# Another split of the second products' matmuls over the gaps between the first products

## The chip, the cores and the metric

The kernel runs on one core of a Trainium2 chip. What is measured is the time of one execution on the device, in microseconds (us), and the median of several executions. A trace of one more execution, taken by the hardware profiler, gives the rows below. A core has engines that run side by side and meet by semaphores: TensorE (PE in the rows, PEld for its weight loads), VectorE (DVE), ScalarE (ACT), GpSimd (POOL) and SyncE (SP), which issues the DMAs.

## The reference

Linear attention over 32 heads is followed by two feed-forward layers on 2304 tokens. The change lies in the two layers:

```python
def _moe_ref(x, w1, w2, w3, w_out):        # x: 2304 x 512, w1, w2: 512 x 1024
    a = x @ w1
    b = x @ w2
    h = a * b @ w3                         # w3: 1024 x 1024
    return (h @ w_out).astype(np.float32)  # w_out: 1024 x 512

def _moe2_ref(x, w_in, w_out):             # w_in: 512 x 2048, w_out: 2048 x 512
    h = x @ w_in
    r = np.maximum(h, 0.0)
    g = r * r
    return (g @ w_out).astype(np.float32)
```

All inputs and outputs are float32.

## The kernel before

**Stages.** The first 245 us are the attention, in which the product w3 @ w_out is also formed, so that the first layer needs one second product only. The rest is `feed_forward`: three blocks of 768 tokens (`SUPERS`) in each layer, and for each of them eight units of 256 hidden columns (`UNITS`). That makes 48 units; 0 to 23 are the first layer (`PHASE` is 24), 24 to 47 the second.

**Precision.** Every operand is split into a high and a low part, and a product is the sum of three (`TERMS`: high by high, high by low, low by high). ScalarE makes the high parts, VectorE the low ones.

**First products.** A unit's product with the first weights is done by Strassen's scheme in Winograd's form: seven products of blocks in place of eight, named in the order of their running P1, P2, P6, P5, P7, P4, P3. `product(u, i)` issues six matmuls of 128x384 for each (line 861). P1, P6, P7 and P4 accumulate in one bank (`y_bank`), P2, P5 and P3 in another (`z_bank`). Between them the other engines take the partial sums out, and each product waits for what it must find or overwrite (lines 840 to 856):
- P6 waits for s1 (ScalarE's copy of `y_bank` behind P1), P7 for s2 (behind P6), P4 for s3 (behind P7); the copies are line 941
- P5 waits for c11 (VectorE adds s1 and `z_bank` behind P2, line 1052), P3 for c22 (s3 and `z_bank` behind P5), P2 of the next unit for c12 (s2 and `z_bank` behind P3)
- P1 of the next unit waits until `y_bank` has been read behind P4: in the first layer by VectorE, which multiplies into c11 (line 1109), in the second by ScalarE's relu into r21 (line 1031)

The results are multiplied or squared, split by ScalarE (`part_hi`, line 948) and VectorE (`part_lo`, line 1061) and stand in `pg` as operands of the second product.

**Second products.** A first-layer unit has 24 matmuls of the second product (`y_piece`, line 883): twelve wide ones of 512 columns and twelve narrow ones of 256, in the order three wide, six narrow, six wide, six narrow, three wide. A second-layer unit has 36, all wide (`o_piece`, line 905). They add up in six banks over the eight units of a block of tokens. Its first matmul waits for all low parts of its unit (`pg_lo`).

**The order of TensorE's work.** It is written out by hand. Behind each first product of unit u, `fill` issues some second-product matmuls: of unit u - 1 behind P6, P5, P7, P4 and P3, and of unit u - 2 behind P1 and P2. How many is told by two tables of cuts, `y_cuts` for first-layer and `o_cuts` for second-layer units, whose differences are the numbers behind P6, P5, P7, P4, P3, P1, P2. So a gap between two first products is filled with work that needs nothing of them, while the other engines work on the bank just finished. Behind the last unit 8 + 36 second-product matmuls stand in a row.

The other engines work through lists of their own in `feed_forward`. ScalarE also splits the weights of the next unit (`w_hi`), token blocks (`x_hi`) and copies finished accumulator banks out (`copy_acc`, behind P7 in the first unit of a new block and behind P1 in the second one); VectorE makes the low parts to these (`w_lo`, line 187; `x_lo`). GpSimd forms sums of weight and token blocks.

Of the kernel before, what the change touches and what calls it, by code (L numbers as in the profile page):

```python
# [725 lines left out]
def feed_forward(nc, wu_dram, wo_dram, x_dram, r_dram, y_dram, out, wprod, ff):  # L726

    with ExitStack() as ctx:
# [101 lines left out]
        def _(pe):  # L830
# [86 lines left out]


            behind = (P6, P5, P7, P4, P3, P1, P2)
            y_cuts = (0, 3, 6, 12, 15, 18, 21, 24)  # L920
            o_cuts = (0, 5, 10, 18, 23, 28, 32, 36)

            def fill(u, i):
                k = behind.index(i)
# [273 lines left out]
```

## Time and profile before

| | us |
|---|---|
| median of 3 executions | 915.22 |
| lowest and highest of them | 914.06, 917.04 |
| the profiled execution | 916.32 |
| its span, first to last instruction | 914.5 |
| TensorE matmuls busy | 890.8 |
| VectorE busy | 582.7 |
| ScalarE busy | 409.4 |
| GpSimd busy | 221.2 |

The busy time of an engine is the time in which at least one of its instructions runs. Matmuls are pipelined: one is recorded as lasting 0.28 to 0.40 us while the next starts 0.12 to 0.23 us after it. So what a row of matmuls costs is read from the start of its first to the start of what follows, never from their lengths. A wait of TensorE appears as idle time in front of a matmul or of its weight load, with the instruction that ended it.

### The profile page before, as it was taken

To read this page: it belongs to the slowest core of one execution; us is meant where nothing else is said; L and a number is where in the kernel's file an instruction comes from. 1 tells how busy PE (TensorE), PEld (TensorE's weight loads), DVE (VectorE), ACT (ScalarE), POOL (GpSimd) and SP (SyncE) were. 2 spreads that over 40 slices of the span, in tenths; PEclk is the share of its full clock that TensorE was granted. 3 is DMA by queue.
4 is the path that set the end of the run, shared out by engine and by line. 5 is a ranking of instruction groups with operands and counts; after the bars stand their busy time and mean duration, and the time that the engine had idled before them with its cause. 6 is when DMAs were issued, how large, how long until landed. Compare 5 with 4: busy or idle time off the path is not lost. (4 is left out here: it accounts for less than half of the span.)

```text
span 914.5 us, 15609 instructions
## 1 busy us (share of the span) xinstructions
PE 890.8 (97%) x6032; PEld 796.8 (87%) x6032; DVE 582.7 (64%) x732; ACT 409.4 (45%) x675; POOL 221.2 (24%) x222
## 2 busy tenths in 40 slices
PE   6899999999889999999999999999999999999998
PEld 6778788888679999999999998989888988989887
DVE  3555555455576666566757688876787776766652
ACT  3545444444633444334533463544544444634333
POOL 0100000000554324432433225332162313113100
PEclk9999999999999999999999999999999999999999
DMA  5535434445241114211231234121223212141201
GB/s 184 159 99 160 133 112 149 136 118 172 88 141 47 48 46 142 90 48 47 99 131 47 70 115 143 65 93 47 111 97 131 77 52 87 47 139 69 70 23 70
DMA packets 62023, 89.19 MB, mean 98 GB/s; under 512 B 29840, under 2 KB 40464, under 8 KB 61200
## 3 DMA queue, kind: packets, MB, share of 16 engines
q1 hardware_dynamic: 61968, 88.45, 29.3%
q8 instruction: 35, 0.57, 0.3%
q14 instruction: 20, 0.16, 0.1%
HBM read 74.13 MB, written 14.30 MB: 97 GB/s over the span
## 5 line engine op out<-in xcount | busy, mean ns | idle before, releaser
L861 PE MATMUL banks<-xc,wc 128*128 128x384 f32 x2016 | 411.4, 339 | 6.1 <-DVE c L1052 2.7
L861 PEld LDWEIGHTS banks<-xc,wc 128*128 128x128 f32 x2016 | 360.0, 188 | 30.4 <-issue 5.5
L941 ACT COPY s<-banks 128x384 f32<-128x384 f32 x144 | 69.2, 481 | 235.9 <-PE banks L861 235.8
L156 POOL TENSOR_TENSOR w_raw<-w_raw 128x256 f32<-128x256 f32 x48 | 36.9, 769 | 440.1 <-DMA w_raw<-in_w_units 440.1
L1052 DVE TENSOR_TENSOR c<-s,banks 128x384 f32<-128x384 f32 x144 | 79.6, 553 | 95.9 <-PE banks L861 59.5
L187 DVE TENSOR_TENSOR wc<-w_raw,wc 128x1024 fp32r<-128x1024 f32 x96 | 117.3, 1230 | 23.1 <-ACT wc L181 23.1
L1061 DVE TENSOR_TENSOR pg<-c,pg 128x384 fp32r<-128x384 f32 x120 | 91.5, 767 | 44.2 <-ACT pg L948 43.4
L905 PE MATMUL banks<-wprod_hi,pg 128*128 128x512 f32 x432 | 113.0, 393 | 0.0
L905 PE MATMUL banks<-wprod_lo,pg 128*128 128x512 f32 x432 | 112.2, 393 | 0.0
L948 ACT CAST pg<-c 128x384 fp32r<-128x384 f32 x120 | 61.9, 515 | 95.2 <-DVE c L1109 55.8
L883 PE MATMUL banks<-pg,wprod_hi 128*128 128x256 f32 (+1 forms) x384 | 97.7, 338 | 1.6 <-DVE pg L1061 1.6
L905 PEld LDWEIGHTS banks<-wprod_lo,pg 128*128 128x128 f32 x432 | 80.0, 188 | 12.2
L181 ACT CAST wc<-w_raw 128x1024 fp32r<-128x1024 f32 x96 | 90.6, 946 | 0.0
L905 PEld LDWEIGHTS banks<-wprod_hi,pg 128*128 128x128 f32 x432 | 79.9, 187 | 12.0
L883 PEld LDWEIGHTS banks<-pg,wprod_hi 128*128 128x128 f32 x384 | 67.9, 188 | 2.4 <-DVE pg L1061 2.4
L476 PEld LDWEIGHTS ps_kv<-vs,ek 128*128 128x128 f32 x512 | 62.1, 198 | 3.6 <-issue 3.6
L883 PE MATMUL banks<-pg,wprod_lo 128*128 128x512 f32 x192 | 65.2, 340 | 0.0
L476 PE MATMUL ps_kv<-vs,ek 128*128 128x65 f32 x512 | 64.8, 281 | 0.0
L202 POOL TENSOR_TENSOR x_sum<-x_raw 128x768 f32<-128x768 f32 x6 | 11.4, 1895 | 184.9 <-DMA x_raw<-x_raw_dram 184.9
L161 POOL TENSOR_TENSOR w_raw<-w_raw 128x256 f32<-128x256 f32 x48 | 49.6, 1033 | 0.0
L1056 DVE SCALAR_TENSOR_TENSOR c<-c 128x384 f32<-128x384 f32 x72 | 47.8, 664 | 2.5
L559 PE MATMUL ps_w<-wout,w 128*128 128x512 f32 x192 | 48.4, 401 | 0.0
(64 smaller groups left out, 922.1 us busy)
## 6 DMA issues: line engine op xcount, KB each, us to landing
w_raw<-in_w_units SPq DMA_DIRECT2D x48, 384.0 KB, 3.9
wo_raw<-in_w_out SPq DMA_DIRECT2D x24, 512.0 KB, 3.5
w_raw<-in_w_units SPq DMA_DIRECT2D x48, 128.0 KB, 3.9
k_raw<-in_kT SPq DMA_DIRECT2D x16, 320.0 KB, 3.1
q_raw<-in_qT SPq DMA_DIRECT2D x16, 320.0 KB, 4.1
stage<-r_dram SPq DMA_DIRECT2D x32, 144.0 KB, 3.0
x_raw_dram<-stage SPq DMA_DIRECT2D x16, 288.0 KB, 3.3
x_raw<-x_raw_dram SPq DMA_DIRECT2D x3, 1536.0 KB, 6.7
```

Of the source, the lines that this page charges most:

```text
L161: pool.tensor_tensor(s4, a12, s2, ALU.subtract).then_inc(ff.s4_made, 1)
L181: act.copy(hi, raw).then_inc(ff.wc_hi, 1)
L187: dve.tensor_tensor(lo, raw, hi.bitcast(F32), ALU.subtract).then_inc(ff.wc_lo, 1)
L476: pe.matmul(ps_kv_v[:, sign, h, :], ek[:, sign, CHUNKS * h + c, :], vs[s][:, c, h, :], start=(c == 0 and h == 0 and sign == 0), stop=False ...
L559: last = pe.matmul(ps_w[:, :], w3[:, a, k * P:(k + 1) * P], wout[:, b, k * D_MODEL:(k + 1) * D_MODEL], start=(i == 0 and k == 0), stop=(i ...
L861: last = pe.matmul(bank, ff.wc[u % 2][:, w, i, k * P:(k + 1) * P], x[:, a, k, :], start=(i in (P1, P2, P5) and t == 0 and k == 0), stop=(t ...
L883: last = pe.matmul(acc[b][:, cols], wprod[w][:, j * D_MODEL + n * P:j * D_MODEL + (n + 1) * P], pg[u % 2][:, a, 0, tokens], start=(j == 0 ...
L905: last = pe.matmul(acc[c], pg[u % 2][:, a, f, c * P:(c + 1) * P], wo[u % 2][:, w, f * D_MODEL:(f + 1) * D_MODEL], start=(j == 0 and m == 0 ...
L941: act.copy(out[:, :], y_bank).then_inc(copied, 1)
L948: act.copy(pg[u % 2][:, HI, f, half * TB:(half + 1) * TB], raw[:, :]).then_inc(pg_hi, 1)
L1052: dve.tensor_tensor(out[:, :], {P2: s1, P5: s3, P3: s2}[i][:, :], z_bank, ALU.add).then_inc(done, 1)
L1061: dve.tensor_tensor(pg[u % 2][:, LO, f, cols], raw[:, :], pg[u % 2][:, HI, f, cols].bitcast(F32), ALU.subtract).then_inc(pg_lo, 1)
```

## The change

Two tables of numbers are other ones. Nothing else differs.

```diff
             behind = (P6, P5, P7, P4, P3, P1, P2)
-            y_cuts = (0, 3, 6, 12, 15, 18, 21, 24)
-            o_cuts = (0, 5, 10, 18, 23, 28, 32, 36)
+            y_cuts = (0, 4, 8, 12, 16, 20, 20, 24)
+            o_cuts = (0, 4, 10, 16, 22, 28, 32, 36)
```

The number of second-product matmuls behind each first product:

| behind | P6 | P5 | P7 | P4 | P3 | P1 | P2 |
|---|---|---|---|---|---|---|---|
| first layer, before | 3 | 3 | 6 | 3 | 3 | 3 | 3 |
| first layer, now | 4 | 4 | 4 | 4 | 4 | 0 | 4 |
| second layer, before | 5 | 5 | 8 | 5 | 5 | 4 | 4 |
| second layer, now | 4 | 6 | 6 | 6 | 6 | 4 | 4 |

The orders of VectorE, ScalarE, GpSimd and SyncE are the same as before. On TensorE three places show what moves. In the rows `xc` and `wc` are the operands of a first product (one row for its first matmul, with its waits, and one for the other five), `pg` and `wprod_...` those of a second one.

TensorE in the first layer, from P7 over P4 to P3, before:

```order
L861 MATMUL banks<-xc,wc 128x384 [waits s2_copied,wc_lo]
L861 MATMUL banks<-xc,wc 128x384 x5
L883 MATMUL banks<-pg,wprod_hi 128x256 x2
L883 MATMUL banks<-pg,wprod_lo 128x256
L883 MATMUL banks<-pg,wprod_hi 128x512 x2
L883 MATMUL banks<-pg,wprod_lo 128x512
L861 MATMUL banks<-xc,wc 128x384 [waits s3_copied]
L861 MATMUL banks<-xc,wc 128x384 x5
L883 MATMUL banks<-pg,wprod_hi 128x512 x2
L883 MATMUL banks<-pg,wprod_lo 128x512
L861 MATMUL banks<-xc,wc 128x384 [waits c22_done]
```

The same place now:

```order
L861 MATMUL banks<-xc,wc 128x384 [waits s2_copied,wc_lo]
L861 MATMUL banks<-xc,wc 128x384 x5
L883 MATMUL banks<-pg,wprod_lo 128x256
L883 MATMUL banks<-pg,wprod_hi 128x512 x2
L883 MATMUL banks<-pg,wprod_lo 128x512
L861 MATMUL banks<-xc,wc 128x384 [waits s3_copied]
L861 MATMUL banks<-xc,wc 128x384 x5
L883 MATMUL banks<-pg,wprod_hi 128x512 x2
L883 MATMUL banks<-pg,wprod_lo 128x512
L883 MATMUL banks<-pg,wprod_hi 128x256
L861 MATMUL banks<-xc,wc 128x384 [waits c22_done]
```

Two of the three narrow matmuls in front of P4 have gone to the gap ahead of P7, and P3 has one narrow matmul more in front of it.

TensorE in the first layer, from P1 over P2 to P6, before:

```order
L861 MATMUL banks<-xc,wc 128x384 [waits pg_raw,wc_lo]
L861 MATMUL banks<-xc,wc 128x384 x5
L883 MATMUL banks<-pg,wprod_hi 128x256 x2
L883 MATMUL banks<-pg,wprod_lo 128x256
L861 MATMUL banks<-xc,wc 128x384 [waits c12_done]
L861 MATMUL banks<-xc,wc 128x384 x5
L883 MATMUL banks<-pg,wprod_hi 128x512 x2
L883 MATMUL banks<-pg,wprod_lo 128x512
L861 MATMUL banks<-xc,wc 128x384 [waits s1_copied]
```

The same place now:

```order
L861 MATMUL banks<-xc,wc 128x384 [waits pg_raw,wc_lo]
L861 MATMUL banks<-xc,wc 128x384 x5
L861 MATMUL banks<-xc,wc 128x384 [waits c12_done]
L861 MATMUL banks<-xc,wc 128x384 x5
L883 MATMUL banks<-pg,wprod_lo 128x256
L883 MATMUL banks<-pg,wprod_hi 128x512 x2
L883 MATMUL banks<-pg,wprod_lo 128x512
L861 MATMUL banks<-xc,wc 128x384 [waits s1_copied]
```

P2 now follows P1 with nothing between them.

TensorE in the second layer, from the first second-product matmul behind P6 to P4, before:

```order
L905 MATMUL banks<-wprod_lo,pg 128x512 [waits pg_lo,wo_lo]
L905 MATMUL banks<-wprod_lo,pg 128x512 x4
L861 MATMUL banks<-xc,wc 128x384 [waits c11_done]
L861 MATMUL banks<-xc,wc 128x384 x5
L905 MATMUL banks<-wprod_lo,pg 128x512 x5
L861 MATMUL banks<-xc,wc 128x384 [waits s2_copied,wc_lo]
L861 MATMUL banks<-xc,wc 128x384 x5
L905 MATMUL banks<-wprod_lo,pg 128x512 x8
L861 MATMUL banks<-xc,wc 128x384 [waits s3_copied]
```

The same place now:

```order
L905 MATMUL banks<-wprod_lo,pg 128x512 [waits pg_lo,wo_lo]
L905 MATMUL banks<-wprod_lo,pg 128x512 x3
L861 MATMUL banks<-xc,wc 128x384 [waits c11_done]
L861 MATMUL banks<-xc,wc 128x384 x5
L905 MATMUL banks<-wprod_lo,pg 128x512 x6
L861 MATMUL banks<-xc,wc 128x384 [waits s2_copied,wc_lo]
L861 MATMUL banks<-xc,wc 128x384 x5
L905 MATMUL banks<-wprod_lo,pg 128x512 x6
L861 MATMUL banks<-xc,wc 128x384 [waits s3_copied]
```

Groups of five, five and eight have become four, six and six.

## Rows read from the trace of the kernel before

**Rows 1.** The page: TensorE's busy time with its share, and its granted clock by slices.

```profile
PE 890.8 (97%) x6032; PEld 796.8 (87%) x6032; DVE 582.7 (64%) x732; ACT 409.4 (45%) x675; POOL 221.2 (24%) x222
...
PEclk9999999999999999999999999999999999999999
```

**Rows 2.** TensorE's waits, 270 to 914 us: total us, times, longest us.

```profile
PE banks L883 <- DVE pg L1061: 1.6, 1, 1.6
PE banks L861 <- DVE c L1052: 0.9, 3, 0.4
PE banks L861 <- ACT r L1031: 0.2, 1, 0.2
```

**Rows 3.** Timeline, a first-layer unit: start us, length us, instruction, count [idle before].

```profile
410.22 0.56 DVE L1052 TENSOR_TENSOR c<-s,banks 128x384 f32<-128x384 f32 x1 [1.19 <-PE banks L861]
...
410.32 1.23 PE L861 MATMUL banks<-xc,wc 128*128 128x384 f32 x6
...
416.68 1.23 PE L861 MATMUL banks<-xc,wc 128*128 128x384 f32 x6
...
417.75 0.40 PE L883 MATMUL banks<-pg,wprod_hi 128*128 128x256 f32 x2
...
417.95 0.48 ACT L941 COPY s<-banks 128x384 f32<-128x384 f32 x1 [1.97 <-PE banks L861]
...
418.11 0.62 PE L883 MATMUL banks<-pg,wprod_hi 128*128 128x512 f32 x2
...
418.57 1.12 PEld L861 LDWEIGHTS banks<-xc,wc 128*128 128x128 f32 x6
418.81 1.21 PE L861 MATMUL banks<-xc,wc 128*128 128x384 f32 x6
...
419.85 0.63 PE L883 MATMUL banks<-pg,wprod_hi 128*128 128x512 f32 x2
...
421.96 1.23 PE L861 MATMUL banks<-xc,wc 128*128 128x384 f32 x6
```

**Rows 4.** The timeline of TensorE in unit 38, second layer.

```profile
743.99 1.23 PE L861 MATMUL banks<-xc,wc 128*128 128x384 f32 x6
...
747.95 1.21 PE L861 MATMUL banks<-xc,wc 128*128 128x384 f32 x6
748.99 1.31 PE L905 MATMUL banks<-wprod_lo,pg 128*128 128x512 f32 x5
750.14 1.23 PE L861 MATMUL banks<-xc,wc 128*128 128x384 f32 x6
751.21 1.31 PE L905 MATMUL banks<-wprod_lo,pg 128*128 128x512 f32 x5
...
755.28 1.23 PE L861 MATMUL banks<-xc,wc 128*128 128x384 f32 x6
756.35 1.31 PE L905 MATMUL banks<-wprod_lo,pg 128*128 128x512 f32 x5
...
759.72 1.23 PE L861 MATMUL banks<-xc,wc 128*128 128x384 f32 x6
```

**Rows 5.** The timeline where P1 of unit 34 waits for ScalarE.

```profile
680.38 0.48 ACT L1031 ACTIVATE r<-banks 128x384 f32<-128x384 f32 x1
...
680.97 0.99 PEld L861 LDWEIGHTS banks<-xc,wc 128*128 128x128 f32 x6 [0.65 <-issue]
...
682.12 1.08 PE L905 MATMUL banks<-wprod_hi,pg 128*128 128x512 f32 x4
```

**Rows 6.** The timeline where a second-product matmul of unit 12 waits for VectorE.

```profile
399.55 3.23 DVE L1061 TENSOR_TENSOR pg<-c,pg 128x384 fp32r<-128x384 f32 x2
...
402.83 0.30 PEld L883 LDWEIGHTS banks<-pg,wprod_hi 128*128 128x128 f32 x2 [0.16 <-DVE pg L1061]
```

**Rows 7.** The timeline of unit 0, whose first products stand in a row.

```profile
245.56 5.46 PE L861 MATMUL banks<-xc,wc 128*128 128x384 f32 x30 [2.41 <-PEq L292]
```

## The prediction

> **What bounds the kernel now.** I read four views, in this order. First the page: the TensorE matmul row shows the engine busy for 890.8 us of a 914.5 us span, and its granted clock is full in every slice [rows 1]. Then the waits of TensorE from 270 us to the end, that is, nearly the whole part that the change touches: five in 644 us, 2.7 us together [rows 2]. So TensorE never starves here; a unit of work takes exactly as long as its matmuls take to issue. Third the timeline of one ordinary unit of each layer. A first-layer unit, from one P1 to the next, lasts 421.96 - 410.32 = 11.64 us [rows 3], a second-layer one 15.73 us. With 24 units each, that is 657 us. Fourth the same timeline for the small differences: two times decide whether a change of order can gain or lose anything.
>
> The one is what a product of six matmuls costs, from its start to the start of what follows. In the first layer the same six 128x384 matmuls take 417.75 - 416.68 = 1.07 us (P7, behind three narrow matmuls) and 419.85 - 418.81 = 1.04 us (P4, behind six) [rows 3]. In the second layer P6 takes 748.99 - 747.95 = 1.04 behind four, P5 751.21 - 750.14 = 1.07 behind five, P4 756.35 - 755.28 = 1.07 behind eight [rows 4]. The other is how far each released product stands behind its release.
>
> **What the change does, by parts.** Nothing is added or removed. Only TensorE's order moves; no DMA issue and no instruction of the other engines moves in its own queue. In the first layer the seven gaps of a unit held 3, 3, 6, 3, 3, 3, 3 second-product matmuls and now hold 4, 4, 4, 4, 4, 0, 4; in the second 5, 5, 8, 5, 5, 4, 4 become 4, 6, 6, 6, 6, 4, 4 (in the order behind P6, P5, P7, P4, P3, P1, P2).
>
> *The gap in front of P4, first layer: a new wait.* P4 needs s3, which ScalarE copies out of the bank that P7 has just filled. P7's last matmul is followed at 417.75; the copy runs from 417.95 for 0.48 us, to 418.43; P4's weight load starts at 418.57 and its first matmul at 418.81 [rows 3]. The six matmuls between take 1.06 us: three narrow in 0.36 (0.12 each), three wide in 0.70 (0.23 each). With four (one narrow, three wide) it is 0.82. P4 is then due at 418.57, while the copy still ends at 418.43. What must lie between the end of a ScalarE result and an undisturbed product is seen once: ScalarE's r21 ended at 680.38 + 0.48 = 680.86, the weight load came at 680.97 (0.11 later), and the product took from there to 682.12, 1.15 us instead of 1.04, 0.11 for the restart [rows 5]. So P4 really starts at 418.43 + 0.11 + 0.11 = 418.65, 0.08 late. There are 24 such gaps (units 1 to 24): 24 x 0.08 = **1.9 us lost**. Bounds: with the signal as quick as from VectorE (its result ended at 399.55 + 3.23 = 402.78, the weight load came at 402.83, 0.05 later [rows 6]) the loss is 0.02 a unit, 0.5 us; with P4 at 1.07 instead of 1.04 after the restart it is 0.11 a unit, 2.6 us. I take 1.9, since the row with ScalarE as releaser is the same kind of wait. Behind P4 nothing else in TensorE's queue cares: its own successors wait for results made long before.
>
> *The same gap, second layer.* Eight become six, P4 comes 2 x 0.23 = 0.46 earlier. P4 was due 8 x 0.23 = 1.85 after P7 and is now due at 1.39 (a five lasts 750.14 - 748.99 = 1.15 [rows 4], 0.23 a matmul), against 0.20 + 0.48 + 0.22 = 0.90 that the copy and its signal need, as above. Covered: nothing.
>
> *The gap between P1 and P2, first layer, now empty.* P2 waits for c12 of the unit before, P6 for the copy of s1. P1's end to P6 was 0.36 + 1.07 + 0.70 = 2.13 and is 1.04 + 0.82 = 1.86; the copy needs 0.90. P3's end to P2 falls from 0.36 + 1.07 + 0.36 = 1.79 to 0.48 + 1.07 = 1.55. P3 ended at 410.32 - 0.36 = 409.96 and VectorE's add at 410.22 + 0.56 = 410.78 [rows 3], 0.82 later, with 0.05 for the signal and 0.11 for the restart 0.98. Both are covered: nothing. The product itself gains: thirty products' matmuls in a row take 5.46 us [rows 7]. Less 0.34 for the last one's own length and 0.11 for the start, 29 steps are left, 0.173 each, and six of them make the 1.04 of the cheapest products. P2 stood behind three narrow ones, so 0.025 a unit.
>
> *Gaps of another size: what a product costs behind them.* Second layer: P5 moves from behind five to behind four, which the rows price at 1.04 instead of 1.07, about 0.025. P7, P4, P3 and P1 move from behind five or eight to behind six. A six of wide matmuls isn't in the trace. Nearest are four (1.04), five and eight (1.07), so each gains between 0 and 0.025. A unit gains 0.025 to 0.125; I take 0.05, because two of the three neighbours are dear, times 22 units: **1.1 us gained** (0.5 to 2.8). First layer: P5, P7, P3, P1 and P6 move from behind three to behind four of mixed shapes. Again nothing of that kind is in the trace; the only even group, the mixed six in front of P4, gives 1.04. With P2's 0.025 a unit gains 0.025 to 0.15. I take 0.06, times 23: **1.4 us gained** (0.6 to 3.4). A page speaks against both terms, below.
>
> *The stretches where VectorE is late already.* In units 4, 12 and 20, and in unit 2, the first second-product matmul waits for VectorE's last lo piece (402.83, 0.16 late [rows 6]; 1.6 us in unit 2 [rows 2]). From P3 of the unit before to this matmul TensorE had 0.36 + 1.07 + 0.36 + 1.07 + 0.70 + 1.06 = 4.62 us of work and will have 0.48 + 1.07 + 1.04 + 0.82 + 1.06 = 4.47. If VectorE's chain hangs on P3 the wait grows by 0.15 to 0.2, if on GpSimd, not at all: 0.1 each, **0.4 us lost** (0 to 0.8). In units 9, 17 and 33 P3 waits for VectorE, 0.9 us in all [rows 2]. In the first layer that chain starts when ScalarE has copied the accumulator banks, whose last matmul stands behind P2 and comes as much earlier as P3 does: nothing for units 9 and 17 (-0.2 to 0.3). In unit 33 there is one second-product matmul fewer in front of the late P3: **0.2 us lost** (0 to 0.3).
>
> **The sum.** 1.9 + 0.4 + 0.2 - 1.1 - 1.4 = 0.0. The profiled execution took 916.32 us with a span of 914.5, the median of the three is 915.22; the terms are differences, so they stand on the median as they are. I forecast **915.2 us**, no change. The terms' bounds give -5.9 to +2.9 together, which is not reached at both ends at once.
>
> Beside the two gains stands this rule. The Trainium skill's page "TensorE: Matmul & The Clock Gate", section "Back-to-back issue gap", makes the warm spacing of matmuls a function of the moving size alone, N/2.4 plus 2.5 ns. The trace disagrees, with 1.04 and 1.07 us for the same six matmuls, and 0.173 us at best where the rule gives 0.1625. If the time nevertheless hung on size alone, both gains would be nil and the sum +2.5.
>
> **The rivals.**
> *B, order is free.* The differences of 0.025 us follow something that the new order keeps (say, every return from a second product costs the same on average). Then the new waits stand alone: 1.9 + 0.4 + 0.2 = 2.5, 917.7 us. For it: of the sizes next to six, five and eight both give 1.07. Against: P2's gain, where a change of shape vanishes altogether. This is what the skill's rule above would come to.
> *C, even groups are cheap everywhere.* All groups are now four or six, and the three even rows nearest to them give 1.04. Gains 2.8 + 3.4 = 6.2, less 2.5: -3.7, 911.5 us. Against: eight is even too and gives 1.07.
> *D, the wait in front of P4 is dearer.* If ScalarE reaches the copy of s3 later than 0.20 behind P7, or the restart disturbs the next groups as well, the wait is 0.15 a unit: 24 x 0.15 = 3.6, plus 0.6, nothing gained but P2's 0.6: 918.8 us, slower. With gains of 1.2 and the late stretches at 0.6, it decides from (2.75 + 1.2 - 0.6) / 24 = 0.14 us a unit. Against: the engine sat idle for 1.97 us before this copy [rows 3].
>
> **How the numbers follow.** Forecast 0.60, B 0.20, C 0.12, D 0.08. A measurement of this kernel tells about 0.3% (2.75 us) from no change, so faster means under 912.5 and slower over 918.0. The forecast's own range is 913.3 to 917.3, all of it within. C lies below 912.5: 0.12, and 0.02 from the forecast's gains at their upper ends: faster 0.14. D lies above 918.0, and of B the part with its waits at the upper bounds (3.7): 0.08 + 0.07 = 0.15 slower. Same 0.71. For the range, C's and D's outer parts stay out: 912.2 to 918.4.
>
> **What would show it.** In the timeline of a first-layer unit P4's weight load should start 0.11 behind the end of the copy of s3 and be put down to ScalarE in TensorE's idle times, in 24 units; if there is no such gap, the first term is wrong. The unit then lasts 11.64 + 0.08 - 0.06 = 11.66. The second-layer unit should last 15.68: 15.61 speaks for C, 15.73 for B. Products behind six wide matmuls at 1.04 or 1.07 tell the same. Unit 33's wait should grow by one wide matmul. The forecast fails if products behind mixed fours cost neither 1.04 nor 1.07, or if a chain that I call covered appears among TensorE's waits.

## The result: 0.44% faster, outside the forecast's range

| | kernel before | changed kernel |
|---|---|---|
| median of 22 executions each, us | 915.5 | 910.99 |
| lowest and highest | 912.28, 919.2 | 906.02, 915.89 |
| ratio, with its 95% interval | | 0.9956 (0.9940 to 0.9971) |

The gain is 4.5 us by the medians, 4.0 by the ratio. I had forecast no change, 912.2 to 918.4 us; the time lies below, 0.5 us from where rival C put it (911.5). A second series of the changed kernel gave the same ratio, 0.9956 (0.9939 to 0.9974).

The profiled execution of the changed kernel has a span of 904.2 us, 10.3 less than that of before. More than half of this difference isn't the change's, as a later section shows.

The page of the changed kernel, the same two rows as [rows 1]:

```profile
PE 884.3 (98%) x6032; PEld 788.3 (87%) x6032; DVE 579.5 (64%) x732; ACT 408.9 (45%) x675; POOL 221.1 (24%) x222
...
PEclk9999999999899999999999999999999999999999
```

The timeline of TensorE in a second-layer unit of the changed kernel (unit 38, as [rows 4]):

```profile
734.68 1.21 PE L861 MATMUL banks<-xc,wc 128*128 128x384 f32 x6
735.73 1.08 PE L905 MATMUL banks<-wprod_hi,pg 128*128 128x512 f32 x4
736.65 1.21 PE L861 MATMUL banks<-xc,wc 128*128 128x384 f32 x6
737.70 1.08 PE L905 MATMUL banks<-wprod_hi,pg 128*128 128x512 f32 x4
...
741.63 1.55 PE L905 MATMUL banks<-wprod_lo,pg 128*128 128x512 f32 x6
743.02 1.21 PE L861 MATMUL banks<-xc,wc 128*128 128x384 f32 x6
744.06 1.55 PE L905 MATMUL banks<-wprod_lo,pg 128*128 128x512 f32 x6
...
750.32 0.51 PE L861 MATMUL banks<-xc,wc 128*128 128x384 f32 x2
```

P4, from 743.02 to 744.06, takes 1.04 us behind six wide matmuls; behind eight it was 1.07 [rows 4]. All seven products of the unit cost 1.04 now. The unit lasts 750.32 - 734.68 = 15.64 us by these rounded starts (15.633 as the mean of many), 0.100 less than before.

The timeline of a first-layer unit of the changed kernel, from P1 on (as [rows 3]):

```profile
404.43 2.25 PE L861 MATMUL banks<-xc,wc 128*128 128x384 f32 x12
...
406.52 0.28 PE L883 MATMUL banks<-pg,wprod_lo 128*128 128x256 f32 x1
...
407.10 1.12 PEld L861 LDWEIGHTS banks<-xc,wc 128*128 128x128 f32 x6
407.32 1.23 PE L861 MATMUL banks<-xc,wc 128*128 128x384 f32 x6
408.39 0.63 PE L883 MATMUL banks<-pg,wprod_hi 128*128 128x512 f32 x2
...
410.71 1.21 PE L861 MATMUL banks<-xc,wc 128*128 128x384 f32 x6
...
411.76 0.28 PE L883 MATMUL banks<-pg,wprod_lo 128*128 128x256 f32 x1
...
411.96 0.48 ACT L941 COPY s<-banks 128x384 f32<-128x384 f32 x1 [2.16 <-PE banks L861]
...
412.49 1.00 PEld L861 LDWEIGHTS banks<-xc,wc 128*128 128x128 f32 x6 [0.19 <-ACT s L941]
412.57 1.24 PE L861 MATMUL banks<-xc,wc 128*128 128x384 f32 x6
413.48 0.36 PEld L883 LDWEIGHTS banks<-pg,wprod_hi 128*128 128x128 f32 x2
413.65 0.63 PE L883 MATMUL banks<-pg,wprod_hi 128*128 128x512 f32 x2
...
415.97 0.34 PE L861 MATMUL banks<-xc,wc 128*128 128x384 f32 x1
```

P1 and P2 stand in a row, twelve matmuls from 404.43 to 406.52, 2.09 us where the two took 2.13 apart. P7 takes 411.76 - 410.71 = 1.05. Then the forecast wait: P4's weight load is put down to ScalarE's s3, idle for 0.19 us before it. It starts at 412.49, and the copy ended at 411.96 + 0.48 = 412.44: 0.05 behind, not 0.11. P4, from its first matmul at 412.57, takes 1.08 us (1.079), 0.035 more than it took before. Not all of this need be the wait's: P6 in this unit stands behind the same four matmuls, one narrow and three wide, has its weight load 0.22 ahead of its first matmul (407.10 and 407.32), and still takes 1.07 (1.066). Measured on P6 the late load costs P4 0.013 us, measured on P4 before it costs 0.035. The unit lasts 11.54 us by these rounded starts (11.547 as the mean of many), also 0.10 less than before.

### The profile page after: what moved, and what is told of

Same layout as the page of the kernel before. It is cut to its first block and busy times, and to the rows that moved or that the text cites. A ratio compares the mean times of both kernels' runs of the same rounds, so it can differ in the third digit from the quotient of the medians.

```text
span 904.2 us, 15609 instructions
## 1 busy us (share of the span) xinstructions
PE 884.3 (98%) x6032; PEld 788.3 (87%) x6032; DVE 579.5 (64%) x732; ACT 408.9 (45%) x675; POOL 221.1 (24%) x222
## 5 line engine op out<-in xcount | busy, mean ns | idle before, releaser
L861 PE MATMUL banks<-xc,wc 128*128 128x384 f32 x2016 | 404.6, 338 | 5.5 <-PEq L292 4.4
L861 PEld LDWEIGHTS banks<-xc,wc 128*128 128x128 f32 x2016 | 353.8, 189 | 29.6 <-issue 7.0
L156 POOL TENSOR_TENSOR w_raw<-w_raw 128x256 f32<-128x256 f32 x48 | 38.9, 811 | 431.1 <-DMA w_raw<-in_w_units 431.1
L187 DVE TENSOR_TENSOR wc<-w_raw,wc 128x1024 fp32r<-128x1024 f32 x96 | 115.2, 1208 | 18.3 <-ACT wc L181 18.3
L883 PE MATMUL banks<-pg,wprod_hi 128*128 128x256 f32 (+1 forms) x384 | 104.1, 338 | 0.1
L883 PEld LDWEIGHTS banks<-pg,wprod_hi 128*128 128x128 f32 x384 | 64.6, 188 | 3.6 <-DVE pg L1061 1.3
L476 PEld LDWEIGHTS ps_kv<-vs,ek 128*128 128x128 f32 x512 | 60.2, 193 | 3.6 <-issue 3.6
L202 POOL TENSOR_TENSOR x_sum<-x_raw 128x768 f32<-128x768 f32 x6 | 13.4, 2240 | 182.3 <-DMA x_raw<-x_raw_dram 182.3
L161 POOL TENSOR_TENSOR w_raw<-w_raw 128x256 f32<-128x256 f32 x48 | 49.7, 1036 | 0.0
```

The source lines that it names most:

```text
L161: pool.tensor_tensor(s4, a12, s2, ALU.subtract).then_inc(ff.s4_made, 1)
L187: dve.tensor_tensor(lo, raw, hi.bitcast(F32), ALU.subtract).then_inc(ff.wc_lo, 1)
L476: pe.matmul(ps_kv_v[:, sign, h, :], ek[:, sign, CHUNKS * h + c, :], vs[s][:, c, h, :], start=(c == 0 and h == 0 and sign == 0), stop=False ...
L861: last = pe.matmul(bank, ff.wc[u % 2][:, w, i, k * P:(k + 1) * P], x[:, a, k, :], start=(i in (P1, P2, P5) and t == 0 and k == 0), stop=(t ...
L883: last = pe.matmul(acc[b][:, cols], wprod[w][:, j * D_MODEL + n * P:j * D_MODEL + (n + 1) * P], pg[u % 2][:, a, 0, tokens], start=(j == 0 ...
```

## The experiments

All are tables of cuts but one. The numbers in the texts are matmuls behind P6, P5, P7, P4, P3, P1, P2. Unit lengths below are from the start of P1 to the next P1 in a regular stretch; they agree within 1 ns from unit to unit of one trace, except in the kernel with the first layer's table alone. "Longer" or "a wait" of a single unit, such as unit 9 or 33, means its length over the regular unit of the same trace. That is more than the idle time in the waits' view: in the kernel before, unit 9's idle time of 0.28 us goes with 0.55 us more.

### One layer's table at a time

```diff
-            o_cuts = (0, 5, 10, 18, 23, 28, 32, 36)
+            o_cuts = (0, 4, 10, 16, 22, 28, 32, 36)
```

> Only the second layer's table is the new one (4, 6, 6, 6, 6, 4, 4); the first layer keeps 3, 3, 6, 3, 3, 3, 3. Theory 1 (the cost of a first product hangs on the group in front of it, 1.04 us behind four or six wide matmuls, 1.07 behind five or eight): the second-layer unit lasts 15.63 us instead of 15.73, the first-layer unit keeps 11.65, and the whole is 22 x 0.10 = 2.2 us faster than before. Theory 2 (the gain came from single long waits that went, 0.55 us in unit 9 and 1.04 in unit 33): it is faster only as far as the wait in unit 33 is gone, 1.0 us, and the rest of the layer gives nothing that lasts.

Measured: 913.03 us against 915.9, ratio 0.9969 (0.9947 to 0.999). The second-layer unit lasts 15.633 us, the first-layer one 11.647. Unit 33 still had its wait, of 1.3 us in this profile, while 19 other units of the layer were 0.100 shorter than before. So theory 2 doesn't account for the gain.

```diff
-            y_cuts = (0, 3, 6, 12, 15, 18, 21, 24)
+            y_cuts = (0, 4, 8, 12, 16, 20, 20, 24)
```

> Only the first layer's table is the new one (4, 4, 4, 4, 4, 0, 4). Theory 1: the first-layer unit lasts 11.55 us instead of 11.65, 23 x 0.10 = 2.3 us faster, less 0.17 in each of units 2, 4, 12 and 20, whose first second-product matmul waits longer: 1.6 us faster than before. Theory 2: what changes is the wait in unit 2 (0.3 instead of 1.9 us) and in unit 9, 2.2 us together, and both are gone here too; the unit in the regular stretch gives 2.3 more. P4's weight load should start 0.05 us behind the end of the copy of s3 in 21 of 24 units, as in the changed kernel.

Measured: 913.55 us against 915.9, ratio 0.998 (0.9951 to 1.0009). The interval holds both theory 1's 1.6 us and no change, so here the trace decides, not the time: the regular first-layer unit lasts 11.547 or 11.560 us, the second-layer unit 15.733. The waits in units 2 and 9 (1.4 and 0.7 us) were there again. The two layers' gains are separate and add up: 0.31% and 0.20% make the 0.44% of the whole within their intervals.

### Which sizes are dear

```diff
-            o_cuts = (0, 5, 10, 18, 23, 28, 32, 36)
+            o_cuts = (0, 2, 9, 18, 21, 28, 29, 36)
```

> One look at the sizes alone: in the second layer the groups behind P6, P5, P7, P4, P3, P1, P2 are 2, 7, 9, 3, 7, 1, 7 wide matmuls. So P5 shows the cost behind two, P7 behind seven, P4 behind nine, P3 behind three, P1 behind seven, P2 behind one, P6 behind seven. Theory 1a (even groups are cheap, odd ones dear, eight being an exception): 1.04 behind two, 1.06 to 1.07 behind all the others. Theory 1b (it is one run-in of the matmul stream that a group interrupts at some point): no such parity, each size has a value of its own, and a group together with its product costs 0.02 us over its smooth rate at the least and 0.07 at the most. Waits in front of P4 and P3 are possible, since three matmuls are few.

Measured, in one execution: 916.84 us, second-layer unit 15.687. The timeline of TensorE in unit 38 of this kernel:

```profile
746.03 0.39 PE L905 MATMUL banks<-wprod_hi,pg 128*128 128x512 f32 x1
746.26 1.21 PE L861 MATMUL banks<-xc,wc 128*128 128x384 f32 x6
747.31 1.78 PE L905 MATMUL banks<-wprod_hi,pg 128*128 128x512 f32 x7
748.92 1.20 PE L861 MATMUL banks<-xc,wc 128*128 128x384 f32 x6
749.97 0.63 PE L905 MATMUL banks<-wprod_lo,pg 128*128 128x512 f32 x2
...
751.49 1.78 PE L905 MATMUL banks<-wprod_lo,pg 128*128 128x512 f32 x7
753.11 1.20 PE L861 MATMUL banks<-xc,wc 128*128 128x384 f32 x6
754.15 2.24 PE L905 MATMUL banks<-wprod_lo,pg 128*128 128x512 f32 x9
...
757.29 0.86 PE L905 MATMUL banks<-wprod_lo,pg 128*128 128x512 f32 x3
```

P7, from 753.11 to 754.15, costs 1.04 behind seven. Parity is out: eight is dear, seven is cheap. What holds together is a group and the product behind it, from the group's start to the product's end, less what they would take at the smooth rates. Those are 0.1733 us for a matmul of 384 columns (shown below) and 0.2267 for one of 512, from the 36 in a row at the end of the kernel before:

```profile
903.16 8.32 PE L905 MATMUL banks<-wprod_lo,pg 128*128 128x512 f32 x36
```

Less the last one's length of 0.39 that is 7.93 / 35. A pair of six and product, 744.06 - 741.63 = 2.43 us in the changed kernel, has 6 x 0.2267 + 1.04 = 2.40 of it, so its price is 0.03. The prices, sharpened by the unrounded starts:

| group of wide matmuls | 1 | 2 | 3 | 4 | 5 | 6 | 7 | 8 | 9 |
|---|---|---|---|---|---|---|---|---|---|
| price of the pair, ns | 13 | 27 | 40 | 20 | 47 | 33 | 33 | 67 | 67 |

All are multiples of about 6.7 ns. A smooth second-layer unit would last 42 x 0.1733 + 36 x 0.2267 = 15.44 us. The kernel before pays 4 x 47 + 67 + 2 x 20 = 295 ns over it, the changed one 3 x 20 + 4 x 33 = 192. Measured are 293 and 193, but four, five, six and eight were priced in these same units; the list is tested only by new mixtures, in the next experiments.

### The list put to the test

```diff
-            y_cuts = (0, 3, 6, 12, 15, 18, 21, 24)
-            o_cuts = (0, 5, 10, 18, 23, 28, 32, 36)
+            y_cuts = (0, 4, 6, 12, 16, 20, 20, 24)
+            o_cuts = (0, 4, 11, 18, 25, 32, 32, 36)
```

> First layer 4, 2, 6, 4, 4, 0, 4 (six matmuls in front of P4 again, the rest as in the changed kernel), second layer 4, 7, 7, 7, 7, 0, 4 (in the order behind P6, P5, P7, P4, P3, P1, P2). Theory: a group and the product behind it cost, over the smooth rate of 15.44 us a unit, a fixed amount that depends on the group's size: 20 ns for four, 33 for six and seven, 47 for five, 67 for eight and nine, 40 for three, nothing where there is no group. The second-layer unit is then 15.44 + 4 x 0.033 + 2 x 0.020 = 15.613 us (15.633 in the changed kernel), 0.4 us in all. In the first layer P4 no longer waits: its weight load comes right behind the matmul before, and P4 falls from 1.079 to 1.044 us, 24 x 0.035 = 0.8 us. Together 1.2 us faster than the changed kernel, 5.7 faster than before. Rival (the products' cost hangs on which product it is, or on its waits, not on the group's size): the second-layer unit stays at 15.63.

Measured: 909.74 us against 915.3, ratio 0.9931 (0.9906 to 0.9956), the fastest kernel of this study by its median, though it wasn't timed side by side with the changed one and their intervals overlap. The second-layer unit: 15.613 us, the forecast to the nanosecond.

```profile
739.84 2.24 PE L861 MATMUL banks<-xc,wc 128*128 128x384 f32 x12
...
745.86 1.78 PE L905 MATMUL banks<-wprod_lo,pg 128*128 128x512 f32 x7
747.48 1.20 PE L861 MATMUL banks<-xc,wc 128*128 128x384 f32 x6
748.52 1.78 PE L905 MATMUL banks<-wprod_lo,pg 128*128 128x512 f32 x7
...
755.46 0.34 PE L861 MATMUL banks<-xc,wc 128*128 128x384 f32 x1
```

(TensorE in unit 38 of this kernel.) In the first layer the forecast was only partly right: the wait in front of P4 is gone, but P4 costs 1.066 instead of 1.044 and the unit 11.527, 0.020 less than in the changed kernel's first profile (11.547) where I wanted 0.035. Taking P4's wait away gained 0.013 on P4 itself. The mixed six costs another amount here than in the kernel before, where the group ahead of it was three and not two. So in the first layer, with its two widths of second-product matmuls, the prices aren't additive by group alone. The order inside a group counts too: in the changed kernel P5, behind three wide and one narrow, costs 1.043, and P6, behind one narrow and three wide, 1.066.

```diff
-            o_cuts = (0, 5, 10, 18, 23, 28, 32, 36)
+            o_cuts = (0, 5, 13, 21, 24, 27, 30, 36)
```

> The first layer as before, the second with the sizes that are dear by the list: 5, 8, 8, 3, 3, 3, 6. Theory: 15.44 + 0.047 + 2 x 0.067 + 3 x 0.040 + 0.033 = 15.774 us a unit, longer than before (15.733) and much longer than in the changed kernel (15.633). Rival (only the number of groups counts, seven here as before): 15.73 or 15.63, as in one of those two.

Measured, in one execution: second-layer unit 15.774 us, as forecast, and dearer than before with seven groups all the same. The whole took 923.99 us, of which the table can answer for 22 x 0.04 = 0.9 only. Against the first profile of the kernel before, 6.8 us had already been lost by the start of unit 3, and the change doesn't reach that stretch; more on this below.

### Does the change of shape cost, or the change of operands

The second-layer second products use 384 of the 512 columns, so that a quarter of the output columns is left out:

```diff
-                last = pe.matmul(acc[c], pg[u % 2][:, a, f, c * P:(c + 1) * P],
-                                 wo[u % 2][:, w, f * D_MODEL:(f + 1) * D_MODEL],
+                last = pe.matmul(acc[c][:, 0:TB], pg[u % 2][:, a, f, c * P:(c + 1) * P],
+                                 wo[u % 2][:, w, f * D_MODEL:f * D_MODEL + TB],
```

> Everything as before, but the second layer's second products are 384 columns wide instead of 512 and leave a quarter of the output columns out, so that all matmuls of a second-layer unit have one shape. Theory: the cost beyond the smooth rate comes from the change of shape between first and second products: all 78 matmuls of a unit issue at 0.1733 us, 13.52 us a unit, with every first product at 1.040 us although the groups are five, five, eight, five, five, four, four. Rival (it comes from the change of operands and banks, or from the waits at each product's start): the unit is 13.52 + 0.29 = 13.81 us, and first products behind five cost 1.067.

Measured: second-layer unit 13.520 us, 78 x 0.17333, with nothing left over. TensorE in unit 38 of this kernel:

```profile
721.20 1.03 PE L905 MATMUL banks<-wprod_lo,pg 128*128 128x384 f32 x5
722.07 1.20 PE L861 MATMUL banks<-xc,wc 128*128 128x384 f32 x6
723.11 1.03 PE L905 MATMUL banks<-wprod_lo,pg 128*128 128x384 f32 x5
723.98 1.20 PE L861 MATMUL banks<-xc,wc 128*128 128x384 f32 x6
725.02 1.55 PE L905 MATMUL banks<-wprod_lo,pg 128*128 128x384 f32 x8
726.40 1.20 PE L861 MATMUL banks<-xc,wc 128*128 128x384 f32 x6
727.44 1.03 PE L905 MATMUL banks<-wprod_lo,pg 128*128 128x384 f32 x5
```

P5 behind five (722.07 to 723.11) and P4 behind eight (726.40 to 727.44) both cost 1.04. The groups, operands, banks and waits are those of before; only the width differs. So in the second layer the whole cost over the smooth rate comes with the change of the moving width (the columns of the operand that streams through), and none with the rest. Why it has the sizes of the list stays open; no run shows it.

### The empty gap alone

```diff
-            y_cuts = (0, 3, 6, 12, 15, 18, 21, 24)
+            y_cuts = (0, 3, 6, 12, 15, 18, 18, 24)
```

> Of the change only the empty gap between P1 and P2 in the first layer; its three narrow matmuls stand with the three wide ones behind P2: 3, 3, 6, 3, 3, 0, 6. Theory: one group fewer, and P6 stands behind the same mixed six as P4, which costs least. P2 falls from 1.067 to 1.040 us and P6 from 1.062 to 1.044, the unit from 11.647 to 11.60, half of what the whole first-layer table gives. Rival (this gap gives nothing or all of it): 11.65 or 11.55.

Measured, in one execution: 912.75 us, first-layer unit 11.613, a third of what the table gives (0.034 of 0.100), not a half. P2 costs 1.048 (forecast 1.040), although nothing stands in front of it and P1 has the same width, and P6 1.066 behind the mixed six (forecast 1.044). The group P4 stands behind doesn't have one price wherever it is put.

### As few groups as possible

```diff
-            y_cuts = (0, 3, 6, 12, 15, 18, 21, 24)
-            o_cuts = (0, 5, 10, 18, 23, 28, 32, 36)
+            y_cuts = (0, 0, 0, 12, 12, 21, 21, 24)
+            o_cuts = (0, 0, 0, 14, 14, 28, 28, 36)
```

> Three groups a unit in place of seven: 12 behind P7, 9 behind P3 and 3 behind P2 in the first layer, 14, 14 and 8 in the second; P6, P5, P7 and P1, P2 follow one another with nothing between. Theory 1 in its wide form (what costs is the number of changes between first and second products, about 0.02 to 0.07 us each): the second-layer unit falls to 15.44 + 3 x 0.05 = 15.6 us or less, the first-layer one to about 11.44 + 3 x 0.04 = 11.56, unless P5, P7 or P2 wait for their release, for which one product of 1.04 us is all that stands between. Rival: the cover is missing, P7 or P5 waits 0.1 to 0.3 us in each unit, and the whole is slower than before by 48 x 0.2 = 10 us.

Measured: 918.39 us against 915.9, ratio 1.0035 (1.0012 to 1.0058), slower. The regular units last 11.507 and 15.640 us: the first is the shortest of all, the second pays 3 x 67 ns, since a long group costs as much as eight. The rival's waits aren't in each unit either, but where VectorE is late. The waits of TensorE from 270 us on:

```profile
PE banks L861 <- DVE c L1052: 6.8, 7, 3.5
```

One of these, in unit 5, in the timeline:

```profile
306.25 1.23 PE L861 MATMUL banks<-xc,wc 128*128 128x384 f32 x6
308.02 2.38 PE L861 MATMUL banks<-xc,wc 128*128 128x384 f32 x12 [0.55 <-DVE c L1052]
```

P5 follows P6 with nothing between and finds c11 missing. The seven waits of this list stand in units 2, 5, 13, 17, 21, 24 and 33; unit 33 alone lasts 21.05 us, 4.3 more than in the kernel before. By the program the other engines have extra work in most of these units (sums and splits of token blocks, finished banks to copy out); such units need the cover that the regular one can spare. Neither theory was right in its size: the regular second-layer unit stayed above the forecast 15.6, and the whole lost 2.5 us by the medians, not 10.

### What a single profile is worth

> The changed kernel once more. Theory: the units in the regular stretches repeat to the nanosecond (11.547 and 15.633 us), while the single long waits are a matter of each execution: the first profile of this kernel had 0.3 us in unit 2 and none in units 9 and 33; this one may have up to 2 us, 0.6 and 1.1 there. Rival: the change itself took these waits away, and they are missing again. The median should be 0.3 to 0.6% under that of before.

> The kernel before once more, one look. Units of 11.647 and 15.733 us as in its first profile. The waits in units 2, 9 and 33, then 1.9, 0.55 and 1.0 us, should differ if they are a matter of the execution; if they return at the same size, they belong to the old order.

Measured: the changed kernel's second series is given above; its profile has a span of 917.8 us, and the one of the kernel before 908.1 us, in reverse order of the medians. The units in the regular stretches repeat: 11.646 and 15.733 before; 11.560 (first profile 11.547) and 15.634 changed. What differs is this, in us:

| | before | before again | changed | changed again |
|---|---|---|---|---|
| start of unit 0 | 245.6 | 241.2 | 242.8 | 248.9 |
| units 0 to 2 | 35.9 | 33.8 | 34.1 | 39.9 |
| units 3 to 24 | 257.64 | 257.69 | 255.61 | 255.84 |
| unit 9 | 12.20 | 12.17 | 11.55 | 11.56 |
| unit 33 | 16.77 | 16.76 | 15.63 | 16.87 |

The attention and the first three units alone spread over 14 us. Part of it is TensorE's clock. The page's slices, [rows 1], give it in tenths and hide this: from 250 to 262 us the granted clock of the first profile of before was 0.86, not full. Over units 0 to 2 it was 0.95 in both profiles of the kernel before, 0.91 in the changed kernel's first and 0.87 in its second. Unit 2 of that second profile shows it:

```profile
279.62 0.79 PE L883 MATMUL banks<-pg,wprod_hi 128*128 128x512 f32 x2 [2.70 <-DVE pg L1061]
...
280.85 2.12 PE L861 MATMUL banks<-xc,wc 128*128 128x384 f32 x6
282.77 0.41 PE L883 MATMUL banks<-pg,wprod_hi 128*128 128x256 f32 x1
```

TensorE had been idle for 2.70 us at a full granted clock. From 281 to 283 us the granted clock was 0.50 (1.2 GHz), and P5 took 282.77 - 280.85 = 1.92 us instead of 1.04. An estimate: the share of the clock that was missing over units 0 to 2, times their length, is 3.1 us in the first profile of the changed kernel and 5.2 in the second. With the idle times in front of the waiting instructions (2.7 us in unit 2; 1.4 instead of 0.2 in unit 0) that makes about the 5.8 us between the two. Here, then, the wait was followed by a stretch at half the clock that cost time as well; behind unit 2's 1.6 us in the kernel before the granted clock stayed 1.00.

The waits of TensorE in the changed kernel's second profile, from 270 us on:

```profile
PE banks L883 <- DVE pg L1061: 2.7, 1, 2.7
PE banks L861 <- DVE c L1052: 1.1, 2, 0.8
```

The first is unit 2, which in the first profile of the same kernel was only 0.3 us longer than the regular unit. Unit 33 had no long wait in one profile of the changed kernel and one in the other; the kernel with only the gap emptied, whose second layer is that of before, had none either. So the wait in unit 33 is a matter of the execution. The kernel before, repeated, doesn't say so by itself: only unit 2's wait went, while those of units 9 and 33 came back at the same size, which I had called the sign that they belong to the old order. For unit 9 this may be so. All seven profiles whose first layer has the old table, or the old one with the one gap emptied, show it at 12.17 to 12.20 us; with a four behind P6 it was missing in three profiles (11.53 to 11.56) and there in one, at 12.28. Why is open.

## Why the prediction was wrong, point by point

**The bound** was read rightly: TensorE never starves, and a unit costs what its matmuls take to issue. Most of what the table changed shows in the regular unit's length. That the granted clock was full in every slice was read too coarsely, as shown above; it doesn't bear on the regular stretches, where it was 1.00.

**The step that failed** is the sizing of three terms, the two gains and the wait in front of P4. The sum set 2.5 us of gains against 2.5 of losses. Measured, the gains were about 5 us (2.1 and 2.5 to 3.0), the wait 0.3 to 1.2 us in place of 1.9, and a wait in unit 9 that was put at nothing gave 0.55 more.

**Groups of another size, second layer.** I priced the sixes between their neighbours, "because two of the three neighbours are dear", at 1.1 us in all. The experiment with sizes and the regular unit show that six costs 1.04 like four: 0.100 a unit, and 21 units from 26 to 46 give 2.1 us. The upper end of the term (2.8) held it.

**Groups of another size, first layer.** I took 0.06 a unit, or 1.4 us. The unit became 0.100 shorter although P4's wait costs 0.013 to 0.035 in it, so the groups gave 0.113 to 0.135, 2.5 to 3.0 us over 22 units. That was within the term's bounds too (3.4). Of P2's part, 0.025, the experiment with the empty gap shows 0.02.

**The wait in front of P4** is there, at the place and in the way described, but costs 0.035 and not 0.08 when P4 is compared with itself before, and 0.013 when it is compared with P6: 24 gaps make 0.8 or 0.3 us, not 1.9. In the second profile of the changed kernel P4 and the group behind it took 0.013 more, so 1.2 us is the most that this term can have. What went wrong in this term is the choice of the row. [rows 5] shows a product that waits for two semaphores (r21 and the weights' low parts), while P4 waits for one. With one, ScalarE's signal is as quick as VectorE's, 0.05 us. The changed kernel shows both: in 21 units the weight load comes 0.05 behind the copy; in units 8, 16 and 24, the first of a token block, P4 waits for a token block's low part as well, and it comes 0.115 behind it, with P4 taking 0.06 more (0.04 in the second profile). That these two things go together is seen in every unit here; that the number of waits is the cause wasn't tried by itself. The lower bound of this term, 0.5, was built on the right row.

**The late stretches.** P6 with its wait for VectorE's last lo piece, in units 5, 13 and 21, grew from 1.06, 1.06 and 1.11 us to 1.20, 1.22 and 1.28 in the changed kernel's first profile; the three lost 0.5 us together against units of the same table, as forecast (0.4 with unit 2). In unit 9 the wait for c22 went, 0.55 us, in both profiles of the changed kernel. I had it at nothing; but in the kernel with the first layer's table alone unit 9 waited again, so this isn't sure to last. Unit 17 kept its 0.5. Unit 33's 0.2 can't be seen beside a wait that comes and goes by 1.1.

**The sum as it came out**, from the first profiles: units 3 to 24 -2.03; unit 25 -0.37, of which 0.24 are two narrow matmuls that now lie in an earlier unit; units 26 to 46 -2.1 without the wait in unit 33; the last unit and tail -0.1. The two narrow matmuls come back in unit 1, ahead of this sum, so their 0.24 doesn't count. That leaves -4.4 us, against -4.5 by the medians.

**The rivals.** C came near in its time (-3.7), partly by luck. Its gains of 6.2 us were about 5, its losses of 2.5 were 0.8 to 1.7, and it had nothing for unit 9. Its reason is wrong: even groups are not cheap as such, seven is and eight isn't. B (order is free) falls with the sizes, and with it the Trainium skill's rule that the spacing hangs on the moving size alone (page "TensorE: Matmul & The Clock Gate", section "Back-to-back issue gap"). That section gives the formula for a single matmul by itself, which the prediction left out; of a stream of weight loads and matmuls it says that both set the spacing, and gives about 131 ns for 512 columns. The trace agrees with the formula only in kind and only where the width doesn't change: 0.1733 us for 384 columns, where it gives 0.1625. It doesn't agree with the figure for the stream: 0.2267 us for 512 columns. D (a dearer wait, 0.15 us a unit) falls with the measured wait, 0.05 a unit at the most.

**What could have been read before.** In the trace of before each size stands in a unit that repeats to the nanosecond. The group and its product taken together are 20, 47 and 67 ns over the smooth rates behind four, five and eight, where the products alone show 1.04, 1.07 and 1.07 us. The product's cost isn't the quantity. The rows didn't hold a six of wide matmuls, so its price stayed open between 20 and 67 ns; what I did with it, taking less than the middle on both open terms while taking the wait above its middle, set the sum to nought. A range that followed the bounds further down (to C's 911.5, which I gave 0.12) would have held the time.

## What to carry to other kernels

Where TensorE alternates between two rows of matmuls of different moving width and never waits, the size of the groups is a cost of its own, here 13 to 67 ns for each return. These prices are those of six matmuls of 384 columns between groups of 512. Which sizes are cheap (here four, six, seven) is found by one profile that holds many sizes at once. Between products of the same width nothing need stand, as far as each product's operands are ready; the cover must be judged in the units where the other engines are late, not in the regular one. Compare units of a regular stretch: within a trace they mostly repeat to a nanosecond, and between the two profiles of the changed kernel they differed by 13 ns at most, while whole executions of one kernel spread over 1%.

## What the hardware showed beyond that

Matmuls of one width in a row issued at 0.1733 us for 384 columns and 0.2267 for 512, at a granted clock of 1.00. Both are the columns at 2.4 GHz plus 13.3 ns: 160.0 and 213.3. With the width changing back and forth, second-layer units cost 173 to 334 ns over these rates, always in multiples of about 6.7 ns. With a single width that remainder was exactly zero over 78 matmuls. I had not expected a cost that depends on how many matmuls have gone by since the last change, and that rises from 20 ns at four to 47 at five and falls to 33 at six.
